# Masking by VectorE in seven attention steps, late routing of ten token tiles, and a split output of the second early tile

## The diff under test

In attention steps 6, 8, ..., 18 TensorE no longer adds the mask; VectorE adds it to the scores in their bank ahead of the row maxima, and the copy of the transposed probabilities in these steps goes from VectorE to ScalarE. After attention VectorE routes only the ten token tiles that were not yet routed, and takes the other eight from the early routing. The ranks of all tiles are asked for after two products of the second early tile's hidden layer instead of after eight. The output of the second early tile is made as 24 split products with the cast weights instead of 8 float32 products with the raw weights. For that, the casting of the last two weight chunks moves ahead, in between the other work of ScalarE and VectorE, and the low part of the hidden layer is made by VectorE. VectorE builds 19 columns of the table of one-hots instead of 18 and ScalarE 10 instead of 11, and the transposes of the first routed tile stand ahead of the low-part products.

```diff
...
 EARLY_NEGABS, EARLY_PICKED = 2, 17
-BY_SCALAR = (20, 22, 24, 26, 28, 30, 32, 34)
+MASKED_BY_DVE = (6, 8, 10, 12, 14, 16, 18)
+BY_SCALAR = (6, 8, 10, 12, 14, 16, 18, 20, 22, 24, 26, 28, 30, 32, 34)
 CASTS = {30: (0, 1), 31: (1, 2), 32: (2, 4), 33: (4, 5), 34: (5, 7), 35: (7, 8)}
...
 EARLY_ORDER = ((0, 0), (0, 1), (1, 0), (1, 1), (0, 2), (1, 2), (2, 0), (3, 0), (2, 2), (3, 2), (2, 1), (3, 1))
-ROUTE_NEGABS, ROUTE_PICKED, ROUTE_GAP, ROUTE_LOW = 2, 17, 18, 28
+ROUTE_NEGABS, ROUTE_PICKED, ROUTE_GAP, ROUTE_LOW, ROUTE_LOADS = 2, 17, 18, 28, 38
...
     BIG, BT, BIGS = 512, 4, (N - GT) // 512
-    ON_DVE, ON_ACT, ON_POOL = (6, 12, 15, 18), (24, 29), (32, 35, 36)
+    ON_DVE, ON_ACT, ON_POOL = (6, 12, 16, 19), (24, 29), (32, 35, 36)
     GB, LAG, DIRECT = 8, 2, 4
...
             late_raw = sb("late_raw", [P, 2 * STG])
-            e_hT = sb("e_hT", [P, FIRST, KF, P])
+            e_hT = sb("e_hT", [P, KF, P])
+            f_hT_h = sb("f_hT_h", [P, KF, P], F32R)
+            f_hT_l = sb("f_hT_l", [P, KF, P], F32R)
...
+        def mask_of(s):
+            i = s // B
+            return mask_first if i == 0 else mask_odd if i % 2 else mask_even
+
...
         v_loaded = [sem(f"v_loaded{b}") for b in range(B)]
+        masked = sem("masked")
         scored, max_found, bias_ready = sem("scored"), sem("max_found"), sem("bias_ready")
...
         eh_done, erelu_done, ehT_done = sem("eh_done"), sem("erelu_done"), sem("ehT_done")
-        ehT_copied = sem("ehT_copied")
+        ehT_copied, fhT_low, tops_kept = sem("ehT_copied"), sem("fhT_low"), sem("tops_kept")
         late_staged = [sem(f"late_staged{c}") for c in range(2)]
...
+            for k in range(8, 10):
+                cast_piece(k)
             act.wait_ge(route, ROUTE_NEGABS)
-            nc.scalar.activation(sp_t[:], t_a[:], ACT.Exp).then_inc(route_act, 1)
+            nc.scalar.activation(sp_t[:, EARLY:], t_a[:, EARLY:], ACT.Exp).then_inc(route_act, 1)
             act.wait_ge(route_act, 1)
-            nc.scalar.activation(rest[:], sp_t[:], ACT.Ln, bias=1.0).then_inc(route_act, 1)
+            nc.scalar.activation(rest[:, EARLY:], sp_t[:, EARLY:], ACT.Ln, bias=1.0).then_inc(route_act, 1)
+            cast_piece(10)
...
                 act.wait_ge(ehT_done, 2 * b + a + 1)
-                nc.scalar.activation(e_hT[:, b, 4 * a:4 * a + 4].rearrange("p k n -> p (k n)"), EHT_ps[a][:],
+                here = f_hT_h if b else e_hT
+                nc.scalar.activation(here[:, 4 * a:4 * a + 4].rearrange("p k n -> p (k n)"), EHT_ps[a][:],
                                      ACT.Copy).then_inc(ehT_copied, 1)
...
             early_relu(0, 0)
+            for k in range(11, 14):
+                cast_piece(k)
             early_relu(0, 1)
             early_turned(0, 0)
+            for k in range(14, 16):
+                cast_piece(k)
             early_relu(1, 0)
...
-            early_relu(1, 1)
...
                 nc.scalar.activation(oh_lo[:, c], col_sq[:, k % 2], ACT.Relu, scale=-1.0, bias=1.0).then_inc(act_onehots, 1)
+                if c == ON_ACT[0] - 1:
+                    early_relu(1, 1)
...
                 early_turned(1, a)
-            for k in range(2 * PIECES, 3 * PIECES):
-                cast_piece(k)
             early_y(0)
...
             act.wait_ge(ids_done, 1)
-            act.wait_ge(tables_ready, 1)
...
             high_x(0, 0)
-            for k in range(3 * PIECES, 4 * PIECES):
-                cast_piece(k)
             early_y(1)
+            act.wait_ge(tables_ready, 1)
             high_x(1, 1)
...
                     dve.wait_ge(scored, s + 1)
+                    if s in MASKED_BY_DVE:
+                        scores = S_ps[s % CH][:].rearrange("p (j n) -> p j n", j=J)
+                        dve.wait_ge(const_ready, ODD_CONSTANTS if s // B % 2 else EVEN_CONSTANTS)
+                        nc.vector.tensor_tensor(scores, scores, mask_of(s)[:].unsqueeze(1).to_broadcast([P, J, P]),
+                                                ALU.add).then_inc(masked, 1)
+                        dve.wait_ge(masked, 1 + MASKED_BY_DVE.index(s))
                     nc.vector.tensor_reduce(negmax[:, s % 4], S_ps[s % CH][:].rearrange("p (j n) -> p j n", j=J),
...
-            def over_e(a):
-                return a.unsqueeze(2).to_broadcast([P, NT, E])
-
...
             logits = LG_ps[:, 0:NT * 2 * E].rearrange("p (t e) -> p t e", e=2 * E)
-            gate, z = logits[:, :, 0:E], logits[:, :, E:2 * E]
-
-            then(nc.vector.tensor_scalar(noisy[:], z, 0.0, None, ALU.max))
-            then(nc.vector.scalar_tensor_tensor(t_a[:], noisy[:], -2.0, z, ALU.mult, ALU.add))
+            gate, z = logits[:, EARLY:, 0:E], logits[:, EARLY:, E:2 * E]
+            here = [P, NT - EARLY, E]
+
+            def late(a):
+                return a[:, EARLY:NT]
+
+            then(nc.vector.tensor_scalar(late(noisy), z, 0.0, None, ALU.max))
+            then(nc.vector.scalar_tensor_tensor(late(t_a), late(noisy), -2.0, z, ALU.mult, ALU.add))
             assert n[0] == ROUTE_NEGABS
+            nc.vector.tensor_copy(oh[:, :, 0:EARLY], e_oh[:]).then_inc(tops_kept, 1)
+            nc.vector.tensor_copy(picked[:, 0:EARLY], e_picked[:, 0:EARLY]).then_inc(tops_kept, 1)
+            nc.vector.tensor_copy(top[:, :, 0:EARLY], e_top[:]).then_inc(tops_kept, 1)
             dve.wait_ge(route_act, 2)
-            then(nc.vector.tensor_tensor(t_a[:], noisy[:], rest[:], ALU.add))
-            then(nc.vector.tensor_tensor(t_a[:], t_a[:], nz[:], ALU.mult))
-            then(nc.vector.tensor_tensor(noisy[:], t_a[:], gate, ALU.add))
+            then(nc.vector.tensor_tensor(late(t_a), late(noisy), late(rest), ALU.add))
+            then(nc.vector.tensor_tensor(late(t_a), late(t_a), late(nz), ALU.mult))
+            then(nc.vector.tensor_tensor(late(noisy), late(t_a), gate, ALU.add))
...
             for a, src in enumerate((noisy, rest)):
-                then(nc.vector.tensor_reduce(top[:, a], src[:], AX_X, ALU.max))
-                then(nc.vector.tensor_tensor(t_a[:], src[:], over_e(top[:, a]), ALU.is_equal))
-                then(nc.vector.tensor_tensor(t_a[:], t_a[:], desc[:], ALU.mult))
-                then(nc.vector.tensor_reduce(code[:], t_a[:], AX_X, ALU.max))
-                then(nc.vector.tensor_tensor(oh[:, a], desc[:], over_e(code[:]), ALU.is_equal))
+                then(nc.vector.tensor_reduce(late(top[:, a]), late(src), AX_X, ALU.max))
+                then(nc.vector.tensor_tensor(late(t_a), late(src), late(top[:, a]).unsqueeze(2).to_broadcast(here),
+                                             ALU.is_equal))
+                then(nc.vector.tensor_tensor(late(t_a), late(t_a), late(desc), ALU.mult))
+                then(nc.vector.tensor_reduce(late(code), late(t_a), AX_X, ALU.max))
+                then(nc.vector.tensor_tensor(late(oh[:, a]), late(desc), late(code).unsqueeze(2).to_broadcast(here),
+                                             ALU.is_equal))
                 if a == 0:
-                    then(nc.vector.scalar_tensor_tensor(rest[:], oh[:, 0], -3e38, noisy[:], ALU.mult, ALU.add))
-            then(nc.vector.tensor_tensor(picked[:, 0:NT], oh[:, 0], oh[:, 1], ALU.add))
+                    then(nc.vector.scalar_tensor_tensor(late(rest), late(oh[:, 0]), -3e38, late(noisy), ALU.mult, ALU.add))
+            then(nc.vector.tensor_tensor(late(picked), late(oh[:, 0]), late(oh[:, 1]), ALU.add))
             assert n[0] == ROUTE_PICKED
+            dve.wait_ge(tops_kept, 3)
             then(nc.vector.tensor_tensor(ex[:, 0], top[:, 1], top[:, 0], ALU.subtract))
...
+            low_piece(8)
             dve.wait_ge(rank_done, 1)
...
+            for k in range(9, 11):
+                low_piece(k)
             dve.wait_ge(ids_done, 1)
             nc.vector.tensor_scalar(token_of[:], ID_ps[:, 0:TILES], float(N // 2), None, ALU.add).then_inc(tokens_ready, 1)
+            for k in range(11, 16):
+                low_piece(k)
+            for a in range(2):
+                dve.wait_ge(ehT_copied, 3 + a)
+                nc.vector.tensor_tensor(f_hT_l[:, 4 * a:4 * a + 4].rearrange("p k n -> p (k n)"), EHT_ps[a][:],
+                                        f_hT_h[:, 4 * a:4 * a + 4].rearrange("p k n -> p (k n)"),
+                                        ALU.subtract).then_inc(fhT_low, 1)
             then(nc.vector.tensor_copy(pair_slot[:], slot_f[:]))
...
             then(nc.vector.tensor_scalar(tile_loads[:], e_of[:, 1], 4.0, None, ALU.mult))
+            assert n[0] == ROUTE_LOADS
+
+            def low_x(t, u):
+                dve.wait_ge(xh_ready, t + 1)
+                nc.vector.tensor_tensor(xT_l[:, u].rearrange("p k n -> p (k n)"), XG_ps[:],
+                                        xT_h[:, u].rearrange("p k n -> p (k n)"), ALU.subtract).then_inc(xl_ready, 1)
+
+            low_x(0, 0)
             then(nc.vector.tensor_tensor(end_at[:], order_eq[:], end_tile[0:1].unsqueeze(1).to_broadcast([1, E, E]),
...
-
-            def low_x(t, u):
```

(60 more changed lines are left out.)

## The program it belongs to

```python
# attention: 4 batches, 8 heads, 576 positions, 64 wide
mask = (rel >= 0) & (rel < 64)
scores = np.where(mask, scale * q @ k.T, -1e9)
x = softmax(scores) @ v                       # (2304 tokens, 512)

# experts: w1 (8, 512, 1024), w2 (8, 1024, 512)
noisy = x @ w_gate + np.log1p(np.exp(x @ w_noise)) * noise
top2 = the two largest of 8 per token, weights = softmax over the two
out[token] += weight * (np.maximum(x[token] @ w1[e], 0) @ w2[e])

# dense: w_in (512, 2048), w_out (2048, 512)
h = out @ w_in
g = h if h >= 1, 0 if h <= -1, else (h + 1)**2 / 4
result = g @ w_out
```

## Baseline

| | us |
|---|---|
| median of three runs | 1062.96 (1062.82 to 1063.3) |
| profiled execution: its own time | 1062.45 |
| profiled execution: span | 1060.8 |
| TensorE busy | 1050.3 (99%) |
| VectorE busy | 346.0 (33%) |
| ScalarE busy | 356.3 (34%) |
| GpSimd busy | 391.3 (37%) |
| mean granted TensorE clock | 0.999 |

### Its profile

One profiled execution on the slowest core, in us unless ns is written; L12 is line 12 of the kernel. 1 busy time (PEld: TensorE's weight loads), 2 busy tenths in 40 slices (PEclk: granted clock), 3 DMA queues, 4 the chain that ended last, 5 costly groups with the idle time before them and its releaser, 6 DMA issues.

```text
span 1060.8 us, 17543 instructions
## 1 busy us (share of the span) xinstructions
PE 1050.3 (99%) x5821; PEld 876.1 (83%) x5822; DVE 346.0 (33%) x700; ACT 356.3 (34%) x827; POOL 391.3 (37%) x307
## 2 busy tenths in 40 slices
PE   9999999999999999999999999999999999999998
PEld 7999768888888888888888887988888888888886
DVE  6789851112221112211112212433232332333221
ACT  5567452222222222222222222433343344334333
POOL 6223269695836437190634508821010010100000
PEclk9999999999999999999999999999999999999999
DMA  7658545849733324133332402230020002101001
GB/s 210 201 177 277 186 150 199 311 164 316 266 130 105 132 65 170 61 119 119 117 120 79 168 21 97 88 94 20 20 80 21 20 20 61 40 1 40 1 1 40
DMA packets 48994, 119.55 MB, mean 113 GB/s; under 512 B 6128, under 2 KB 11376, under 8 KB 48432
## 3 DMA queue, kind: packets, MB, share of 16 engines
q0 software_dynamic: 16688, 62.66, 17.4%
q1 hardware_dynamic: 18864, 32.36, 9.6%
q10 hardware_dynamic: 13392, 23.86, 6.6%
HBM read 86.61 MB, written 32.24 MB: 112 GB/s over the span
## 4 chain that ended last, share of the span: by engine, by line
PE 96%; ACT 2%; DVE 1%; DMA 1%; issue 0%; POOL 0%; ACTq 0%; SPq 0%; DVEq 0%; POOLq 0%
PE bank L1555 7%; PE bank L1557 7%; PE bank L1574 7%; PE bank L1572 7%; PE bank L1556 7%; PE bank L1573 7%; PE bank L1623 6%; PE bank L1625 6%; PE bank L1624 6%; PE bank L1616 6%; PE bank L1618 6%; PE bank L1617 6%; PE bank L1580 3%; PE bank L1323 3%; PE bank L1349 2%; PE bank L1539 2%
## 5 line engine op out<-in xcount | busy, mean ns | idle before, releaser
L506 POOL TENSOR_TENSOR Wl<-stage,Wh 128x2048 fp32r<-128x2048 f32 x36 | 165.8, 4605 | 3.0
L1196 DVE COPY y_out<-bank 128x512 f32<-128x512 f32 x41 | 28.3, 691 | 346.6 <-PE bank L1574 346.6
L1238 DVE SCALAR_TENSOR_TENSOR bank<-bank,square 128x512 f32<-128x512 f32 x72 | 50.3, 699 | 254.9 <-ACT square L872 254.9
L1555 PE MATMUL bank<-Wh,xT_h 128*128 x328 | 132.4, 404 | 0.9 <-issue 0.9
L1557 PE MATMUL bank<-Wh,xT_l 128*128 x328 | 128.4, 391 | 0.0
L1574 PE MATMUL bank<-Wh,hT_l 128*128 x328 | 128.0, 390 | 0.0
L1572 PE MATMUL bank<-Wh,hT_h 128*128 x328 | 127.8, 390 | 0.1
L1573 PE MATMUL bank<-Wl,hT_h 128*128 x328 | 127.7, 389 | 0.0
L1556 PE MATMUL bank<-Wl,xT_h 128*128 x328 | 127.7, 389 | 0.0
L840 ACT ACTIVATE hT_h<-bank 128x512 fp32r<-128x512 f32 x82 | 44.7, 596 | 246.1 <-PE bank L1580 246.1
L504 POOL CAST Wh<-stage 128x2048 fp32r<-128x2048 f32 x36 | 68.5, 1904 | 145.3 <-PE bank L1574 139.8
(11 more groups left out here) (236 smaller groups left out, 1739.6 us busy)
## 6 DMA issues: line engine op xcount, KB each, us to landing
stage<-w POOLq DMA_DIRECT2D x30, 1024.0 KB, 5.7
y_sorted<-y_out ACTq DMA_DIRECT2D x41, 256.0 KB, 2.1
x_in<-x_sorted ACTq DMA_DIRECT2D x37, 256.0 KB, 2.7
x_sorted<-gath_b SPq DMA_DIRECT2D x20, 256.0 KB, 4.3
v_ring<-vW SPq DMA_DIRECT2D x36, 128.0 KB, 4.0
x_rows<-x_blk SPq DMA_DIRECT2D x36, 128.0 KB, 3.1
x_sorted<-gath_a SPq DMA_DIRECT2D x17, 256.0 KB, 4.2
k_ring<-kT SPq DMA_DIRECT2D x8, 512.0 KB, 5.0
```

The source lines that it names most:

```text
L506: nc.gpsimd.tensor_tensor(Wl[:, s, cols], stage[:, c % 2], Wh[:, s, cols], ALU.subtract).then_inc(w_ready, 1)
L1555: nc.tensor.matmul(H_ps[a][:], xT_h[:, u, k], high, start=(k == 0), stop=False)
```

## On the chip

About level: a run takes 0.21% less time than it did.

The changed kernel takes 1061.53 us, the median of 22 runs, against 1063.57 us for the kernel before in as many. The ratio is 0.9979 with a 95% interval of 0.9973 to 0.9985, so it is 2.2 us faster (1.6 to 2.9 us). The forecast was 3.1 us. It was reckoned from the 1062.96 us of three runs; from there the measured ratio gives 1060.7 us, which lies in the range of the forecast.

The account below looks back on a forecast made before the run. TensorE was taken to bound the kernel where the change acts. The terms 1.2 + 1.4 + 0.8 - 0.3 = 3.1 us less gave a forecast of 1059.9 us, range 1059.0 to 1061.4 us.

Parts of the forecast that it names:

- The masks: Attention steps: seven mask products of 0.21 us leave TensorE, 1.5 us, counted as 1.2 us because a weight load may show.
- VectorE and ScalarE would cause no new wait: Masked attention steps: VectorE gains an addition and loses a same-size copy, ScalarE has room for it; no new wait expected.
- The split output: Second early tile's output: 24 split products take 5.5 us instead of 6.9 us for 8 float32 products, 1.4 us less.
- the wait for the one-hots: Token search after attention: TensorE's 0.80 us wait for ScalarE's one-hots goes, as tables come more than 2 us earlier.
- The chain behind the token numbers: Before the first routed tile: weights and gathered rows ready about a microsecond before use; 0.3 us counted for a short wait.
- The strongest way to the other side: First routed tile: VectorE late with its operand, a 5 us wait giving 1065 us; chance of slower overall 0.04.
- Nothing later takes it back: Behind the change: TensorE stays full to the end, so the 3.1 us saved is kept.

## Review

### Why the prediction was right in its direction and too large in its size

The outcome was 2.2 us faster where 3.1 us was forecast. The main cause is TensorE's work and wait that the change takes away, some 3.7 us (1.5 for the masks, 1.4 for the output, 0.8 for the wait), less what the first routed tile's rows cost by coming late. That loss is the term that was mis-sized: it was put at 0.3 us and was 1.7 us. When the five low pieces of the weights were made to read one operand from PSUM instead of SBUF, with nothing else changed in order or length (the values were then wrong, so this is a test only), the kernel took 1059.60 us, 0.9963 of the time before instead of 0.9979, and the gain rose to 3.9 us.

**The masks (forecast 1.2 us, with 0.3 us kept back for a weight load that might show).** The seven products of 0.21 us each went in full. The way of TensorE from the fifth attention step to the first early tile fell from 100.88 to 99.40 us, by 1.48 us, 0.3 us more than counted. No weight load showed: behind a step's transposes the next scores start after 0.27 us, just as the mask product did before. A step with the mask product in the kernel before, and one without it in the changed kernel, timelines of TensorE:

```profile
30.32 0.44 PE L1359 MATMUL bank<-ident,x_blk 128*128 128x128 f32 x2
30.59 0.38 PE L1314 MATMUL bank<-mask_even,ident_b 128*128 128x512 bf16 x1
30.81 1.05 PE L1323 MATMUL bank<-k_ring,q_bd 128*128 128x128 f32 x8
31.70 0.60 PE L1333 MATMUL bank<-ident,probs 128*128 128x128 f32 x4
```

```profile
31.47 0.44 PE L1394 MATMUL bank<-ident,x_blk 128*128 128x128 f32 x2
31.74 1.06 PE L1358 MATMUL bank<-k_ring,q_bd 128*128 128x128 f32 x8
32.64 0.60 PE L1368 MATMUL bank<-ident,probs 128*128 128x128 f32 x4
```

The eight score products still take 0.9 us from start to start (0.89 us before). Measured alone, the masks took 1.2 us off the time (0.1 to 2.2 us). That VectorE and ScalarE would cause no new wait was right.

**The split output (forecast 1.4 us) and the wait for the one-hots (forecast 0.8 us).** Together they came as forecast. With the low pieces reading PSUM, TensorE's way from the first early tile to the second routed tile fell from 39.62 to 37.12 us. Of these 2.5 us, 0.26 us is a shorter idle time at the entry of the second tile (0.65 against 0.91 us), which no step of the forecast counted, and the rest, 2.2 us, matches 1.4 + 0.8. Taken apart it is a little different: the search for the tokens took 0.94 us of TensorE instead of 1.89 us, and some 1.3 us are left for the output. The idle 0.80 us in the search was gone in every run with the late routing.

**The chain behind the token numbers (forecast 0.3 us lost).** This step failed. It reasoned that VectorE had idle time for the low pieces and that the gathered rows would be ready about a microsecond before their use. The room on VectorE was there: the changed kernel shows no wait of TensorE for a low piece. What was not seen is that the pieces hold up another engine. They came to stand right behind the token numbers, where GpSimd issues the first gather, and the issue took 3.69 us instead of 1.30 us. It began 2.1 us earlier than before and ended 0.3 us later, so all that the earlier routing had won for the rows was lost. TensorE, which came to them earlier by the work saved, waited 1.69 us. The wait depends on how long the rows take to land behind the issue: another execution with the same hold-up waited 0.51 us, and why the landing differs was not settled. In the slower one a DMA of 16 KB in the queue of instructions ran from 138.89 to 140.55 us, beside the rows, and in the other it was over at 135.62 us; no run tests whether that matters.

Three runs show that the hold-up comes from the low pieces and needs both of their operands in SBUF. With the pieces reading PSUM the issue took 1.08 us beside the same 3.1 us of VectorE work. With the two low halves, which read PSUM, ahead of the pieces, it took 1.08 us as well, and the kernel took 0.9972 of the time before (0.9961 to 0.9982); the next two gathers, now beside the pieces, took 1.41 and 1.48 us instead of 0.95 us. With the part behind attention alone the issue took 3.69 us again, without the masks. The Trainium skill, in "SBUF — State Buffer", section "Who interferes with whom", says: "A DVE instruction with two SBUF inputs contends with a GpSimd instruction that reads SBUF", and also that one with at most one such input, outside its two-port modes, does not. The trace agrees, with 3.69 us against 1.08 us, if the indirect DMA, which takes its row numbers from SBUF, counts as such a GpSimd instruction. In the kernel before, though, issues beside the same pieces took 0.95 and 0.97 us.

**The strongest way to the other side** was VectorE being late with the first routed tile's low operand, at 1065 us. It did not happen; the queue of work on VectorE cost TensorE nothing by itself. The danger was one engine further.

**Nothing later takes it back.** This was right. From the first transposes of the first routed tile's hidden layer (151.47 us before, 151.22 us changed) to the end of the span it is 909.3 us before and 909.6 us in the changed kernel, where 0.4 us was lost once at a tile's start near 203 us. The kernel with the masks alone lost 0.3 us at the same tile, and the other three kernels did not, so the loss belongs neither to the masks nor to the rest of the change.

### What to carry to other kernels

When cheap elementwise work is moved into an engine's idle time, look not only at whether that engine has room but at what the others do in that window: if VectorE reads two operands from SBUF there, an indirect DMA that GpSimd must issue at that moment can be late, by 2.6 us here. Put work that reads one operand from PSUM beside the urgent issue, as it cost nothing here, and the work on two SBUF operands where no gather is awaited. And compare two traces by stretches between the same instructions: the spans were equal here, at 1060.8 us each, although 2 us had gone, because one start was 1.6 us later and 0.4 us was lost once far behind the change.

### What the runs showed of the hardware that was not expected

The length of the hold-up varies. Beside five low pieces in a row the first gather's issue was held to the end of the last of them, 2.6 us (3.69 against 1.08 us), in two executions. When the second gather was issued beside them, 0.12 us behind their start, it was held about 0.5 us, which is the rest of one piece. In the kernel before, four low pieces run from 140.70 to 143.24 us, and the gather that is issued at 141.24 us is not held at all:

```profile
140.70 2.54 DVE L940 TENSOR_TENSOR Wl<-late_raw,Wh 128x512 fp32r<-128x512 f32 x4 [0.27 <-DVE share L1181]
```

```profile
141.24 0.97 POOL L663 DMA_INDIRECT gath_a<-x_rows,token_of  x1 [0.30 <-issue]
```

The next one, issued at 142.52 us, took 0.95 us and was not held either. So two operands in SBUF are what makes a hold-up possible, but they do not make it each time.

The six traces together show a pattern in when it strikes. Twenty-two of GpSimd's issues began while VectorE ran an instruction with two operands in SBUF or as it started. Of the nine that began 0.04 to 0.36 us behind the start of such an instruction, eight took 1.30 to 3.69 us and one 1.05 us. The thirteen that began within 0.03 us of a start, or 0.54 us or more behind the last one, took 0.95 to 1.02 us. Beside no such instruction, three issues near 690 us took 1.11 to 1.21 us, and none took longer. In the kernel with the low halves ahead, and in the one with the pieces reading PSUM, a gather late in attention fell 0.25 us behind the start of such a piece and took 1.30 us; in the kernel before, the same gather fell 0.54 us behind a start and took 1.02 us. From the kernel with the low halves ahead:

```profile
103.34 1.29 DVE L953 TENSOR_TENSOR Wl<-stage,Wh 128x512 fp32r<-128x512 f32 x2
```

```profile
103.59 1.30 POOL L619 DMA_INDIRECT e_rows<-x_rows,e_token  x1 [6.32 <-DMA e_rows<-x_rows,e_token]
```

This fits the guess that it depends on the moment at which the issue reads its indices against the bounds of the instructions, but no run varied that moment on purpose. Why the first gather was held for five pieces and the others for one stays open.

The second point is small: at the start, an idle time of TensorE of 1.7 or 2.2 us was followed by a granted clock of 0.50 (1.2 GHz) over about three microseconds, in the changed kernel and in that with the masks alone. After 0.3 to 1.2 us of idle time at the same place the clock stayed at 1.00 in the windows of 5 us. Both kernels with the drop reach the fifth step at 15.4 and 15.9 us, the others at 13.4 to 13.9 us.
